# Second mixture: eleven of twelve y tiles transposed by DMA as 16-bit planes, with the output products two tiles behind the hidden products

### Which function is being tuned?

```python
def _moe2_ref(x, w_in, w_out, g_ln):
    h = x @ w_in                                   # 1536x512 @ 512x1024
    e = np.exp(h - np.max(h, axis=-1, keepdims=True))
    sm = e / (np.sum(e, axis=-1, keepdims=True) + 1e-09)
    solu = h * sm
    mu = np.mean(solu, axis=-1, keepdims=True)
    var = np.mean((solu - mu) ** 2, axis=-1, keepdims=True)
    ln = (solu - mu) / np.sqrt(var + 1e-06) * g_ln
    return (ln @ w_out).astype(np.float32)         # 1536x1024 @ 1024x512
```

### What was edited?

For tiles 0 to 10, y is read as 16-bit halves: GpSimd copies the low halves and ScalarE the high halves into two planes of 128x1024 16-bit elements. ScalarE's queue issues one transposing DMA for each plane. GpSimd and ScalarE copy the transposed halves back into float32 words, in two blocks of 512 words, and ScalarE and VectorE split the words into upper and lower parts. Tile 11 keeps TensorE's transposes. TensorE's order is h of tile t, out of tile t-2. yt_hi and yt_lo have one buffer each, and a semaphore `s_o2a` marks the first half of an output product. VectorE's order is row maximum, product and statistics of tile t, lower part of tile t-1, norm of tile t.

```diff
@@ -25,6 +25,7 @@
 F32 = mybir.dt.float32
 F32R = mybir.dt.float32r
 BF16 = mybir.dt.bfloat16
+U16 = mybir.dt.uint16
 ALU = mybir.AluOpType
 ACT = mybir.ActivationFunctionType
 AX = mybir.AxisListType
@@ -212,8 +213,10 @@
 
         sb(top, "rest", [P, DM], F32)
         w_late = sb(top, "w_late", [P, NL, 2, 2, DM], F32R)
-        yt_hi = [yt_hi, sb(top, "yt_hi_1", [P, NF2, P], F32R)]
-        yt_lo = [yt_lo, sb(top, "yt_lo_1", [P, NF2, P], F32R)]
+
+        planes = sb(top, "planes", [P, 2, DFF2], U16)
+        turned_planes = sb(top, "turned_planes", [P, 2, DFF2], U16)
+        words = sb(top, "words", [P, 2, DM], F32)
 
         def loads(k):
 
@@ -257,9 +260,13 @@
         s_pw = sem("pool_rstd")
         s_rs = sem("dve_scale")
         s_y = sem("dve_norm")
+        s_plane = [sem("pool_y_low_halves"), sem("act_y_high_halves")]
+        s_turn = [sem("low_halves_transposed"), sem("high_halves_transposed")]
+        s_word = [sem("pool_y_t_low_halves"), sem("act_y_t_high_halves")]
         s_yt = [sem("pe_y_t0"), sem("pe_y_t1")]
         s_yh = [sem("act_y_hi0"), sem("act_y_hi1")]
         s_yl = [sem("dve_y_lo0"), sem("dve_y_lo1")]
+        s_o2a = sem("pe_out2_first_half")
         s_o2 = sem("pe_out2")
         s_ev = sem("act_out")
         s_mh = sem("pool_minus_half")
@@ -292,6 +299,18 @@
                 dve.wait_ge(s_x2h, KT * c + d + 1)
                 nc.vector.tensor_tensor(xs(x_lo, c, d), like(pa[d], c), xs(x_hi, c, d),
                                         ALU.subtract).then_inc(s_x2l, 1)
+
+        def halves(w):
+            return w.bitcast(U16).rearrange("p (n e) -> p e n", e=2)
+
+        def plane(e):
+            return planes[:, e, :]
+
+        def turned(e):
+            return turned_planes[:, e, :]
+
+        def turned_words(b):
+            return words[:, b, :]
 
         def col(k, n=1):
             return st[:, k:k + n]
@@ -1128,6 +1147,16 @@
                 for t in range(NT):
                     pool.wait_ge(s_va, t + 1)
                     nc.gpsimd.tensor_tensor(col(RSTD), col(VE), col(MH), ALU.pow).then_inc(s_pw, 1)
+                    if t == NT - 1:
+                        continue
+                    pool.wait_ge(s_y, t + 1)
+                    upto(s_turn[0], pool, 16 * t)
+                    nc.gpsimd.tensor_copy(plane(0), halves(y[:])[:, 0]).then_inc(s_plane[0], 1)
+                    pool.wait_ge(s_turn[0], 16 * (t + 1))
+                    for b in range(2):
+                        upto(s_yl[b], pool, t)
+                        nc.gpsimd.tensor_copy(halves(turned_words(b))[:, 0],
+                                              turned(0)[:, 512 * b:512 * b + 512]).then_inc(s_word[0], 1)
 
             @block.scalar
             def _(act):
@@ -1140,22 +1169,53 @@
                                          p2[t % 2][:, :, :], ACT.Exp, bias=col(NM),
                                          accum_out=col(SUM)).then_inc(s_e2, 1)
 
+                def out_copy(t):
+                    act.wait_ge(s_o2, t + 1)
+                    upto(s_st_out[t % 2], act, 16 * (t // 2))
+                    nc.scalar.activation(osb[:, t % 2, :], po2[t % 2][:, :], ACT.Copy).then_inc(s_ev, 1)
+
+                def turn(t):
+
+                    act.wait_ge(s_y, t + 1)
+                    upto(s_turn[1], act, 16 * t)
+                    nc.scalar.activation(plane(1), halves(y[:])[:, 1], ACT.Copy).then_inc(s_plane[1], 1)
+                    for e in (1, 0):
+                        act.wait_ge(s_plane[e], t + 1)
+                        upto(s_word[e], act, 2 * t)
+                        act.dma_start(turned(e).rearrange("p (f n) -> p f n", f=NF2), plane(e),
+                                      transpose=True).then_inc(s_turn[e], 16)
+
+                def yt_upper(t):
+                    if t == NT - 1:
+                        for b in range(2):
+                            act.wait_ge(s_yt[b], 1)
+                            act.wait_ge(s_o2 if b else s_o2a, t)
+                            nc.scalar.activation(yt_hi[:, 4 * b:4 * b + 4, :], pt2[b][:, :, :],
+                                                 ACT.Copy).then_inc(s_yh[b], 1)
+                        return
+                    act.wait_ge(s_turn[1], 16 * (t + 1))
+                    for b in range(2):
+                        upto(s_yl[b], act, t)
+                        nc.scalar.activation(halves(turned_words(b))[:, 1], turned(1)[:, 512 * b:512 * b + 512],
+                                             ACT.Copy).then_inc(s_word[1], 1)
+                    for b in range(2):
+                        act.wait_ge(s_word[0], 2 * t + b + 1)
+                        act.wait_ge(s_word[1], 2 * t + b + 1)
+                        upto(s_o2 if b else s_o2a, act, t)
+                        nc.scalar.activation(yt_hi[:, 4 * b:4 * b + 4, :].rearrange("p f n -> p (f n)"),
+                                             turned_words(b), ACT.Copy).then_inc(s_yh[b], 1)
+
                 exp2(0)
                 x2_hi(act, NCH - 1)
-                for t in range(NT + 2):
+                for t in range(NT):
                     if t >= 2:
-                        act.wait_ge(s_o2, t - 1)
-                        upto(s_st_out[t % 2], act, 16 * (t // 2 - 1))
-                        nc.scalar.activation(osb[:, t % 2, :], po2[t % 2][:, :],
-                                             ACT.Copy).then_inc(s_ev, 1)
-                    if t + 1 < NT:
+                        out_copy(t - 2)
+                    if t < NT - 1:
+                        turn(t)
                         exp2(t + 1)
-                    if t < NT:
-                        for b in range(2):
-                            act.wait_ge(s_yt[b], t + 1)
-                            upto(s_o2, act, t - 1)
-                            nc.scalar.activation(yt_hi[t % 2][:, 4 * b:4 * b + 4, :], pt2[b][:, :, :],
-                                                 ACT.Copy).then_inc(s_yh[b], 1)
+                    yt_upper(t)
+                out_copy(NT - 2)
+                out_copy(NT - 1)
 
             @block.vector
             def _(dve):
@@ -1193,42 +1253,37 @@
                     dve.wait_ge(s_pw, t + 1)
                     nc.vector.tensor_tensor(col(SC), col(RSTD), col(INV), ALU.mult).then_inc(s_rs, 1)
                     dve.wait_ge(s_rs, t + 1)
-                    upto(s_yt[1], dve, t)
+                    upto(s_plane[0], dve, t)
+                    upto(s_plane[1], dve, t)
                     nc.vector.tensor_scalar(y[:], so[:], col(MV), col(SC), ALU.subtract,
                                             ALU.mult).then_inc(s_y, 1)
 
                 def y_lo(t):
                     for b in range(2):
                         dve.wait_ge(s_yh[b], t + 1)
-                        nc.vector.tensor_tensor(yt_lo[t % 2][:, 4 * b:4 * b + 4, :], pt2[b][:, :, :],
-                                                yt_hi[t % 2][:, 4 * b:4 * b + 4, :],
+                        whole = pt2[b][:, :, :] if t == NT - 1 else turned_words(b).rearrange("p (f n) -> p f n", f=4)
+                        nc.vector.tensor_tensor(yt_lo[:, 4 * b:4 * b + 4, :], whole,
+                                                yt_hi[:, 4 * b:4 * b + 4, :],
                                                 ALU.subtract).then_inc(s_yl[b], 1)
 
-                row_max2(0)
-                product(0)
                 for t in range(NT):
+                    row_max2(t)
+                    product(t)
                     stats(t)
                     if t == 0:
                         x2_lo(dve, NCH - 1)
-
-                    if t == 0:
-                        norm(t)
-                    if t + 1 < NT:
-                        row_max2(t + 1)
-                    if t > 0:
-                        norm(t)
-                    if t + 1 < NT:
-                        product(t + 1)
-                    y_lo(t)
+                    if t >= 1:
+                        y_lo(t - 1)
+                    norm(t)
+                y_lo(NT - 1)
 
             @block.tensor
             def _(pe):
                 def y_t(t):
+
                     pe.wait_ge(s_y, t + 1)
+                    pe.wait_ge(s_x2l, KT * NCH)
                     for b in range(2):
-                        upto(s_yl[b], pe, t)
-                        if t == 0:
-                            pe.wait_ge(s_x2l, KT * NCH)
                         for k in range(4):
                             f = 4 * b + k
                             last = nc.tensor.transpose(pt2[b][:, k, :], y[:, P * f:P * f + P], id_sb[:])
@@ -1245,26 +1300,23 @@
                     for f in range(4 * b, 4 * b + 4):
                         for hi in passes:
                             last = nc.tensor.matmul(
-                                po2[t % 2][:, :], part_[t % 2][:, f, :], wpart(NF2 + f, hi, 0),
+                                po2[t % 2][:, :], part_[:, f, :], wpart(NF2 + f, hi, 0),
```

(31 more changed lines are left out.)

### What did one profiled run look like?

The page is one execution under the profiler, slowest core; times in us unless marked ns, Lnnn a source line. Parts: engine busy times, 40 slices in busy tenths (PEclk is TensorE's granted clock), DMA queues, the critical chain, the costliest instruction groups (busy, mean ns, idle before and its releaser), DMA issues.

```text
span 657.8 us, 10532 instructions
## 1 busy us (share of the span) xinstructions
PE 641.6 (98%) x3516; PEld 556.2 (85%) x3516; DVE 456.8 (69%) x855; ACT 363.0 (55%) x683; POOL 159.9 (24%) x138
## 2 busy tenths in 40 slices
PE   8989999999999999999999999999999999999998
PEld 6889989899999998888888888888888888888886
DVE  4869878888888885987556555576666565555553
ACT  5758877777777895665445444465555222222122
POOL 4256577656676750000000000000000000000000
PEclk9989999999999999999999999999999999999999
DMA  7768777686878611331000000011110000000001
GB/s 211 208 166 214 174 181 186 157 211 175 221 176 214 162 50 25 96 123 39 0 1 0 1 0 2 17 48 49 48 50 16 1 17 16 33 16 17 33 16 49
DMA packets 26324, 56.20 MB, mean 85 GB/s; under 512 B 6320, under 2 KB 8880, under 8 KB 26288
## 3 DMA queue, kind: packets, MB, share of 16 engines
q1 hardware_dynamic: 26000, 55.58, 31.9%
q10 hardware_dynamic: 288, 0.16, 0.1%
HBM read 25.40 MB, written 3.19 MB: 43 GB/s over the span
## 4 chain that ended last, share of the span: by engine, by line
PE 78%; POOL 9%; DMA 7%; SPq 2%; issue 2%; ACT 1%; DVE 1%; POOLq 0%; ACTq 0%
PE out L1247 10%; PE h L357 10%; PE acc L1100 7%; PE acc L1101 7%; PE acc L1102 7%; PE h L338 6%; PE h L339 6%; PE h L340 6%; PE pv_out L876 5%; PE probs_t L852 4%; DMA k_hl<-qk_lo 3%; DMA moved<-pv_sb 3%; PE scores L837 2%; PE scores L838 2%; POOL qk_lo L548 2%; POOL x_f L569 2%
## 5 line engine op out<-in xcount | busy, mean ns | idle before, releaser
L724 DVE TENSOR_SCALAR_CACHE_REDUCE junk<-scores 128x768 bf16<-128x768 f32 x96 | 91.5, 954 | 17.7 <-PE scores L838 16.4
L1130 POOL TENSOR_TENSOR st<-st 128x1 f32<-128x1 f32 x12 | 6.6, 549 | 392.7 <-DVE st L1189 392.7
L730 DVE TENSOR_TENSOR pt_lo<-probs_t,pt_hi 128x512 fp32r<-128x512 f32 x144 | 95.9, 685 | 7.6 <-ACT pt_hi L637 6.2
L637 ACT ACTIVATE pt_hi<-probs_t 128x512 fp32r<-128x512 f32 x144 | 80.8, 596 | 27.1 <-PE probs_t L852 26.0
L630 ACT ACTIVATE probs<-scores,nmax 128x768 f32<-128x768 f32 x96 | 86.4, 900 | 10.7 <-DVE junk L724 8.4
L977 ACT ACTIVATE u_sb<-h 128x512 f32<-128x512 f32 x48 | 28.7, 598 | 112.4 <-PE h L340 112.4
L852 PE MATMUL probs_t<-id_sb,probs 128*128 128x128 f32 x576 | 79.9, 274 | 1.4 <-DVE pt_lo L730 0.7
L876 PE MATMUL pv_out<-pt_hi,v_hl 128*128 128x256 f32 x288 | 79.5, 305 | 0.0
L852 PEld LDWEIGHTS probs_t<-id_sb,probs 128*128 128x128 f32 x576 | 68.1, 141 | 7.2 <-issue 1.5
L876 PE MATMUL pv_out<-pt_lo,v_hl 128*128 128x256 f32 x288 | 72.9, 282 | 0.0
L837 PE MATMUL scores<-k_hl,q_hh 128*128 128x384 f32 x192 | 65.8, 343 | 2.9 <-DMA k_hm<-marks 1.3
(11 more groups left out here) (128 smaller groups left out, 1506.3 us busy)
## 6 DMA issues: line engine op xcount, KB each, us to landing
w_raw<-in_w SPq DMA_DIRECT2D x16, 512.0 KB, 4.1
qk_raw<-in_qk_t SPq DMA_DIRECT2D x15, 384.0 KB, 4.8
q_hh<-qk_hi SPq DMA_DIRECT2D x30, 192.0 KB, 3.9
w_raw<-in_w SPq DMA_DIRECT2D x16, 256.0 KB, 2.6
v_raw<-in_v SPq DMA_DIRECT2D x16, 192.0 KB, 2.8
q_lm<-qk_lo SPq DMA_DIRECT2D x16, 192.0 KB, 4.5
k_hl<-qk_lo SPq DMA_DIRECT2D x16, 192.0 KB, 4.8
moved<-pv_sb SPq DMA_DIRECT2D x16, 192.0 KB, 3.0
```

What stands on the lines that cost most here:

```text
L637: nc.scalar.activation(blocks(pt_hi, jj, g), bankful(jj, g), ACT.Copy).then_inc(s_ph[b], 1)
L724: nc.vector.tensor_scalar(junk[:, j % 2], ps[j % 2][:, :, 0:HALF], -SCALE, None, ALU.mult, ALU.min, accum_out=nmax[:, j % 2:j % 2 + 1]).th ...
L730: nc.vector.tensor_tensor(blocks(pt_lo, jj, g), bankful(jj, g), blocks(pt_hi, jj, g), ALU.subtract).then_inc(s_pl[b], 1)
```

### How fast was the old version?

| what | value |
|---|---|
| median of 3 runs | 662.45 us (660.54 to 662.48) |
| the profiled execution, own time | 659.61 us |
| its span in the profile | 657.8 us |
| TensorE busy (PE) | 641.6 us, 98% of the span |
| VectorE (DVE) / ScalarE (ACT) / GpSimd (POOL) busy | 69% / 55% / 24% |
| granted TensorE clock over the span | 0.997 |
| first and last start of a y transpose on TensorE | 528.8 and 648.1 us |
| mean of one lower-part subtraction of 128x512 on VectorE | 0.686 us |
| window 540 to 560 us: PE / DVE / ACT / POOL busy | 20.00 / 9.96 / 4.00 / 1.09 us |

### Faster or slower?

The kernel now needs 1.2% less time.

| kernel | median us | ratio to the kernel before, 95% interval |
|---|---|---|
| before | 661.5 (659.55 to 662.48, 4 runs) | |
| changed | 653.61 (651.0 to 654.7, 4 runs) | 0.9879 [0.9837, 0.992] |

The changed kernel is 1.2% faster, about 8 us. The prediction on record was 654.5 us, reckoned from a median of 662.45 us; a fourth run of the kernel before brought that median to 661.5. The profiled execution has a span of 650.9 us at a granted clock of 0.997.

The account below looks back on a forecast made before the run. The prediction took TensorE to bound the second mixture: -9.4 us for eleven transpose sets, +0.8 at the start and +0.5 at the end gave -8.1 us, 654.4 us. It forecast 654.5 us, range 651.5 to 686.

Parts of the forecast that it names:

- Price of a transpose set: TensorE, second mixture: eight transposes of a tile take 0.80 us, 1.38 at tile 0; removing eleven sets saves 9.4 us.
- The added loop fits in a tile: Norm to norm through planes, DMA transposes, word copies and splits: 5.7 us plus the DMAs, against TensorE's 10.9 us a tile.
- That estimate of the DMAs: Two 256 KB transposing DMAs in the added loop, half overlapped: 4 to 5 us together, where up to 5 would fit.
- Start and end: Second mixture: a gap of about 0.8 us before tile 0's product, and perhaps 0.5 us at the end from ScalarE's longer queue.
- The predicted -8.1: Whole kernel: -9.4 us for transposes, +0.8 at the start, +0.5 at the end, giving 654.4 us.
- The strongest way to the other side: Added loop: DMA transposes take 8 us, loop 13.7 us against 11.7, kernel about 686 us; chance of slower overall 0.43.

### Why was the prediction right, and where its parts were off?

The main cause of the measured outcome: TensorE bounds the second mixture, and the change takes eleven sets of eight transposes off it. The period of a tile fell from about 11.8 to 10.88 us. It is shown by a kernel that puts only the transposes back, with nobody reading them and all else of the changed kernel kept: it took 661.39 us, against 653.61 changed, and 661.17 for the kernel before timed beside it.

- **Price of a transpose set: 0.80 us predicted, 0.90 measured.** The prediction took the set as the time from its first transpose to the next matmul. The matmuls right behind them also start more slowly: in the kernel before, the first pair of h matmuls after a set takes 0.54 us to the next start, 0.45 otherwise. The sum was 1.4 + 10 x 0.8 = 9.4 us; with the measured set it is 1.5 + 10 x 0.9 = 10.5 us.
- **The added loop fits in a tile: right, but by another route than the one summed.** The prediction went from norm through planes, transposing DMAs, word copies and splits, 5.7 us plus 4 to 5 for the DMAs. That estimate of the DMAs had no row behind it, and above 5 us the sum would not have fitted; they took 4.2 us, from the first issue (535.34) to the low words (539.54). Tighter in the changed kernel is a route the prediction left out. ScalarE's queue is held 2.75 us by the issue of the two DMAs, the exponential stands behind them, and product, statistics, the subtraction for the tile before and the next norm behind that. Norm to norm it is 10.37 us against TensorE's 10.88. Since the prediction had no sum for this route, that it fitted too, by 0.5 us, was luck. A third DMA issued from ScalarE made the period 11.75 us and the time 669.18; the same three from SyncE's queue left it at 10.88 and 654.56. With only the two DMAs moved to SyncE's queue the period stayed 10.88 and the time 653.57.
- **Start and end: 0.8 + 0.5 us predicted, about 0.6 + 1.4 measured.** The prediction allowed 0.8 us of waiting for the first transposed tile, and 0.5 us at the end for ScalarE's longer queue. At the start TensorE stands 0.4 us between h and the first output product, and 0.2 us more go within that product. At the end the products of tile 10 and the transposes of tile 11 come 0.6 us late each, and smaller delays make up the rest: there the product of tile 9 is followed by that of tile 10 with no h between. The cause at the end is not ScalarE's last operations but the whole loop: its ten rounds up to tile 10 take 104.2 us, TensorE's work in them 103.6.
- **The sum.** -10.5 + 0.6 + 1.4 = -8.5 us. From the end of the last h work ahead of the first products to the end of TensorE's last matmul the two profiles differ by 125.7 - 117.2 = 8.5 us; the medians by 7.9. The predicted -8.1 came so close in part by luck: the sets were priced 1.1 us too low and start and end 0.7 us too low, and the two errors nearly cancel.
- **The strongest way to the other side**, transposes that take 8 us and a kernel of 686 us, did not come. That a loop longer than TensorE's work makes the kernel slower than before is real: with a third DMA on ScalarE the loop was 0.9 us longer and the kernel took 669.18 us. But there it was the issue of the DMAs that made the loop long, and not, as the prediction feared, the time that they take.

The spans of the two profiled executions differ by only 6.9 us, because the changed one reached the second mixture 1.6 us later, in a part of the program that the change does not touch.

The Trainium skill, page "DMA: Bandwidth & Descriptors", section "Rules for kernel authors", says that spreading DMAs over issuing engines gives no bandwidth and "only saves sequencer issue time". The runs agree as far as they go: the transposing DMAs land 2.8 us (median) after their issue from either queue, and issued from SyncE's they no longer hold ScalarE for 2.75 us.

### What carries over to other kernels?

Price work taken off a bounding engine by the period of a whole tile with and without it, not by its own span, since its neighbours may restart slowly. Before work moves to another path, sum each loop of that path, and count in it the time that issuing a DMA holds the engine whose queue issues it; if it stands ahead of an operation on the loop, a queue with nothing else to do is the safer place. A path that lasts almost as long as the bounding engine's tile costs nothing in the middle and shows at both ends, where less other work covers it.

### What did the runs show of the hardware?

- Issuing a transposing DMA of one plane (128x1024 16-bit elements, 256 KB) held the queue 1.24 to 1.33 us in mid mixture, on ScalarE or SyncE; the plain 256 KB store showed 0.34 us. The transposing DMA landed 2.8 us after issue against 2.0 us for the store, and used about 1,056 packets (23,232 for 22 planes).
- A GpSimd power on one column took 0.55 us in the kernel before, where VectorE read the row from PSUM beside it, and 0.92 us in the changed kernel, where it started 0.17 us after VectorE had begun a subtraction of two SBUF tiles (542.55 against 542.38). With the third DMA on SyncE it started 0.09 us ahead of that subtraction (571.85 against 571.94) and took 0.55 again, though the two overlapped. The other way round, a VectorE product of single columns took 0.14 us alone and 0.68 when it started during GpSimd's word copies (567.49 us in the profile with the two DMAs on SyncE).
- The Trainium skill, page "GPSIMD Engine Reference", section "1. Specifications", names contention with VectorE instructions that have two SBUF inputs; these rows agree, and in them it is the one that started second that took longer.
- A copy of 512 16-bit halves into every second half of SBUF words took 0.78 us on ScalarE and on GpSimd alike, where the plane copy of 1024 halves took 1.06 and 1.04 us. Whether that is the stride of the write or the two engines writing the same words at once was not tried.
